# Attention and two MLPs on one core: the second MLP turns raw tokens, and the norm's two factors are applied elsewhere

**Profiler page.** One profiled execution on the slowest core, in us unless ns is written; L12 is line 12 of the kernel. 1 busy time (PEld: TensorE's weight loads), 2 busy tenths in 40 slices (PEclk: granted clock), 3 DMA queues, 4 the chain that ended last, 5 costly groups with the idle time before them and its releaser, 6 DMA issues.

```text
span 739.1 us, 12543 instructions
## 1 busy us (share of the span) xinstructions
PE 713.1 (96%) x4276; PEld 666.1 (90%) x4276; DVE 509.2 (69%) x934; ACT 441.7 (60%) x948; POOL 360.7 (49%) x350
## 2 busy tenths in 40 slices
PE   7999999999999999899999999959999999999998
PEld 5999999999999988799899899848999999999996
DVE  5889889898989896988988888886532322222222
ACT  5888788888888877988887877943311111111110
POOL 6553644445453653878978798765530604000000
PEclk9999999999999999999999999979999999999999
DMA  7122020203120030011001101112210110000002
GB/s 247 34 64 74 26 81 16 80 16 96 30 66 16 2 114 1 1 58 57 27 32 59 57 1 58 57 58 62 109 58 1 58 57 1 1 1 0 1 36 93
DMA packets 18236, 35.19 MB, mean 48 GB/s; under 512 B 1680, under 2 KB 2704, under 8 KB 18064
## 3 DMA queue, kind: packets, MB, share of 16 engines
q1 hardware_dynamic: 17904, 34.02, 14.3%
q10 hardware_dynamic: 288, 0.59, 0.2%
HBM read 32.25 MB, written 2.36 MB: 47 GB/s over the span
## 4 chain that ended last, share of the span: by engine, by line
PE 91%; DVE 4%; ACT 3%; issue 1%; DMA 1%; SPq 0%; DVEq 0%
PE hb L603 32%; PE ob L644 23%; PE sc L504 12%; PE pv_ps L528 10%; PE sc L513 9%; PE misc L477 2%; PE misc L480 1%; DMA qrawA<-in_q 1%; DVE neg_part L888 0%; PE pv_ps L549 0%; PE misc L549 0%; DVE pt_lo L906 0%; ACT den L795 0%; DVE tok L1030 0%; ACT xt_hi L769 0%
## 5 line engine op out<-in xcount | busy, mean ns | idle before, releaser
L603 PE MATMUL hb<-xt_hi,wi_hi 128*128 128x384 f32 x336 | 114.8, 342 | 9.8 <-DVE xt_lo L961 5.2
L603 PE MATMUL hb<-xt_hi,wi_lo 128*128 128x384 f32 x336 | 114.1, 340 | 0.0
L603 PE MATMUL hb<-xt_lo,wi_hi 128*128 128x384 f32 x336 | 113.9, 339 | 0.0
L870 ACT ACTIVATE silu<-hb 128x384 f32<-128x384 f32 x36 | 17.7, 491 | 144.8 <-PE hb L603 144.8
L644 PE MATMUL ob<-wo_hi,gt_hi 128*128 128x512 f32 x252 | 99.8, 396 | 1.4 <-DVE gt_lo L1000 1.4
L644 PE MATMUL ob<-wo_lo,gt_hi 128*128 128x512 f32 x252 | 99.6, 395 | 0.0
L644 PE MATMUL ob<-wo_hi,gt_lo 128*128 128x512 f32 x252 | 99.6, 395 | 0.0
L1071 DVE TENSOR_TENSOR silu<-hb,silu 128x384 f32<-128x384 f32 x36 | 20.1, 558 | 113.7 <-ACT silu L870 113.7
L906 DVE TENSOR_TENSOR pt_lo<-sc,pt_hi 128x384 fp32r<-128x384 f32 x192 | 95.1, 551 | 3.4 <-ACT pt_hi L737 2.1
L737 ACT ACTIVATE pt_hi<-sc 128x384 fp32r<-128x384 f32 x192 | 80.4, 492 | 25.8 <-PE sc L513 22.1
L723 ACT ACTIVATE prob<-sc,neg_max 128x1152 f32<-128x1152 f32 x72 | 89.4, 1242 | 2.9 <-DVE neg_max L894 2.9
(11 more groups left out here) (139 smaller groups left out, 1716.4 us busy)
## 6 DMA issues: line engine op xcount, KB each, us to landing
wraw<-in_moe_w_out SPq DMA_DIRECT2D x7, 1024.0 KB, 5.0
wraw<-in_moe_w_in SPq DMA_DIRECT2D x4, 1024.0 KB, 5.0
wraw<-in_moe_w_gate SPq DMA_DIRECT2D x3, 1024.0 KB, 5.1
wraw<-in_moe_w_val SPq DMA_DIRECT2D x3, 1024.0 KB, 5.1
vrawA<-in_v SPq DMA_DIRECT2D x8, 288.0 KB, 2.7
vrawB<-in_v SPq DMA_DIRECT2D x8, 288.0 KB, 2.9
qrawA<-in_q SPq DMA_DIRECT2D x8, 256.0 KB, 2.7
qrawB<-in_q SPq DMA_DIRECT2D x8, 256.0 KB, 3.5
```

The lines of the kernel that those rows point to most:

```text
L603: ins = nc.tensor.matmul(bank[:, 0:BLOCK], w[i][:, d, col], x[j][:, d, BLOCK * nb:BLOCK * nb + BLOCK], start=d == 0 and n == 0, stop=d == ...
L870: nc.scalar.activation(silu[m % 2], hb[2 * (m % 2)][:, 0:BLOCK], ACT.Silu).then_inc(silu_done, 1)
```

**Old kernel.**

- median of 3 runs: 742.38 us (741.25 to 742.56)
- the profiled execution's own time: 740.86 us
- its span, first to last instruction: 739.1 us
- TensorE busy: 713.1 us, 96%
- VectorE, ScalarE, GpSimd busy: 509.2, 441.7, 360.7 us
- mean granted TensorE clock: 0.992 of full speed

**Computes.**

```python
def _moe_ref(x, w_in, w_out, a, b):            # d_ff = 2048
    h = x @ w_in
    P = a[0] + a[1] * h + a[2] * h**2 + a[3] * h**3
    Q = 1.0 + np.abs(b[0]) * np.abs(h) + np.abs(b[1]) * h**2
    return (P / (Q + 1e-06)) @ w_out

def _moe2_ref(x, w_gate, w_val, w_out, rms_g): # d_ff = 1536
    rms = np.sqrt(np.mean(x * x, axis=-1, keepdims=True) + 1e-06)
    xn = x / rms * rms_g
    g = xn @ w_gate
    silu = g * (1.0 / (1.0 + np.exp(-g)))
    return (silu * (xn @ w_val)) @ w_out
```

**Change tried.**

- `normalise` no longer multiplies the tokens; it ends with the Newton step (`newton_root`). The raw tiles are turned. The channel factor is multiplied onto the turned tile in its PSUM bank (`tokens_scale`, VectorE; channels now lie on partitions, so the factor is a column, `g_col`), and then split as before.
- The token factors become a row: `turn_scales(n)` turns three tiles' factors, broadcast over 128 columns, by TensorE into a PSUM bank; `row_copy(n)` (ScalarE) copies them to `rrow`. In each unit of the second MLP VectorE multiplies gate and value in PSUM by that row, in place, before silu and before the product; the gate as soon as its 12 matmuls are done (`s1_gate`).
- Order between the MLPs: tiles 0 to 2 are turned in units 45 to 47 of the first MLP (`RAW_AT`); unit m=0 follows the second products of tiles 4 and 5; the other turns, products of tiles 6 to 8, squares and roots are spread over m=0 to m=5. `root(2)` (Ln and Exp) stands behind m=4, between silus. The turns share two banks in the order `TURNS`.
- GpSimd splits the last value chunk one unit earlier. `squares` has a buffer of its own; some small buffers are placed elsewhere.
- At the start, chunk 1 of head B goes to `pv_ps` (`prep_bank`) and doesn't wait for the copy of chunk 0, and `kraw` of head B is loaded from SP's queue, behind the q loads. `rms_g` is loaded as a column, 4 bytes apiece, in place of a broadcast.

```diff
+TURNS = [("x", n) for n in range(TILES + 3)] + [("r", 0)] + [("x", TILES + t) for t in (3, 4, 5, 6)] + [("r", 1), ("x", TILES + 7), ("x", TILES + 8), ("r", 2)]
+RAW_AT = {45: 0, 46: 1, 47: 2}
...
-            for dst, src in ((coef_a, a), (coef_b, b), (rms_row, rms_g)):
+            for dst, src in ((coef_a, a), (coef_b, b)):
                 sp.dma_start(dst[:], src.partition_broadcast(P)).then_inc(small, 16)
+            with nc.allow_non_contiguous_dma(reason="one column of 128 factors for each of four blocks"):
+                sp.dma_start(g_col[:], rms_g.rearrange("(k p) -> p k", p=P)).then_inc(small, 16)
...
-                if k >= 10 and c < NC1:
-                    return [(2 * c + 3, k - 10)]
+                first = 9 if c == NC1 - 1 else 10
+                if k >= first:
+                    return [(2 * c + 3, k - first)]
...
+        def prep_bank(x, h, c):
+            if isinstance(h, int) and h == 0 and (x == 0 or c == 1):
+                return first_bank(c)
+            return misc
...
+            def bank_free(turn):
+                j = TURNS.index(turn)
+                if j >= 4:
+                    kind, n = TURNS[j - 2]
+                    if kind == "x":
+                        pe.wait_ge(xt_lo, n + 1)
+                    else:
+                        pe.wait_ge(row_done, n + 1)
+            def turn_scales(n):
+                pe.wait_ge(rms_v, 6 * n + 6)
+                bank_free(("r", n))
+                for j in range(BT):
+                    t = BT * n + j
+                    ins = nc.tensor.transpose(rbank(n)[:, P * j:P * j + P], rfin[:, t:t + 1].to_broadcast([P, P]), ident[:])
+                ins.then_inc(row_t, 1)
...
-                    pe.wait_ge(normed, t + 1)
+                    pe.wait_ge(acc_done, TILES * (NC1 - 1) + t + 1)
...
-            for t in (0, 1, 2):
-                turn_tokens(t, True)
-            first_product(UNITS * NC1)
-            second_product(*left[2])
-            second_product(*left[3])
-            for t in (3, 4):
-                turn_tokens(t, True)
-            second_product(*left[4])
-            turn_tokens(5, True)
-            first_product(UNITS * NC1 + 1)
             for u in range(UNITS * NC1, UNITS * (NC1 + NC2)):
-                if u >= UNITS * NC1 + 2:
-                    first_product(u)
-                if u == UNITS * NC1 + 2:
-                    for t in (6, 7, 8):
-                        turn_tokens(t, True)
+                first_product(u)
+                m = u - UNITS * NC1
+                if m == 0:
+                    turn_scales(0)
+                    second_product(*left[2])
+                if m == 1:
+                    second_product(*left[3])
+                    turn_tokens(3, True)
+                    second_product(*left[4])
+                    turn_tokens(4, True)
+                if m == 2:
+                    turn_tokens(5, True)
+                    turn_tokens(6, True)
+                if m == 3:
+                    turn_scales(1)
+                    turn_tokens(7, True)
+                    turn_tokens(8, True)
+                if m == 5:
+                    turn_scales(2)
...
-            for x in range(2):
-                act.dma_start(kraw[x][:], k[x, 0:1].rearrange("o (p t) d -> p (o t) d", t=KEY_TILES)).then_inc(raw_k[x], 16)
+            act.dma_start(kraw[0][:], k[0, 0:1].rearrange("o (p t) d -> p (o t) d", t=KEY_TILES)).then_inc(raw_k[0], 16)
...
             seed(last)
-            for t in (0, 1, 2):
-                tokens_hi(t, True)
+            root(0)
             g_hi_part(last - 1)
             g_hi_part(last)
             square(4)
             square(5)
+            row_copy(0)
             root(1)
...
                 nc.scalar.activation(gt[0][:, f, BLOCK * nb:BLOCK * nb + BLOCK], silu[m % 2], ACT.Copy).then_inc(g_hi, 1)
+                if m == 0:
+                    square(6)
+                if m == 1:
+                    tokens_hi(3, True)
+                    square(7)
+                    tokens_hi(4, True)
+                    square(8)
+                if m == 2:
+                    tokens_hi(5, True)
+                    tokens_hi(6, True)
+                if m == 3:
+                    row_copy(1)
+                    tokens_hi(7, True)
+                    tokens_hi(8, True)
+                if m == 4:
+                    root(2)
+                if m == 5:
+                    row_copy(2)
...
+            def tokens_scale(t):
+                dve.wait_ge(xt_t, TILES + t + 1)
+                bank = xbank(TILES + t)[:].rearrange("p (d n) -> p d n", d=DK)
+                nc.vector.tensor_tensor(bank, bank, g_col[:].unsqueeze(2).to_broadcast([P, DK, P]), ALU.mult).then_inc(xt_scaled, 1)
...
+                dve.wait_ge(s1_gate, m + 1)
+                dve.wait_ge(row_done, nb + 1)
+                nc.vector.tensor_tensor(gate, gate, rrow[:, col], ALU.mult).then_inc(gate_done, 1)
+                dve.wait_ge(s1_done, u + 1)
+                nc.vector.tensor_tensor(val, val, rrow[:, col], ALU.mult).then_inc(val_done, 1)
+                dve.wait_ge(val_done, m + 1)
                 dve.wait_ge(silu_done, m + 1)
-                nc.vector.tensor_tensor(s, hb[2 * (m % 2) + 1][:, 0:BLOCK], s, ALU.mult).then_inc(g_full, 1)
+                nc.vector.tensor_tensor(s, val, s, ALU.mult).then_inc(g_full, 1)
```

More of the change, by code:

```diff
@@ L101, in build @@
         rms_bias = sbuf(top, "rms_bias", [P, 1])
-        rms_row = sbuf(top, "rms_row", [P, D])
+        g_col = sbuf(top, "g_col", [P, DK])
         ssq = sbuf(top, "ssq", [P, TILES])
@@ L455, in _ @@
                     split_w(order[j], n)
-            for j, n in behind_units(UNITS * NC1) + behind_units(UNITS * NC1 + 1):
-                split_w(order[j], n)
+            split_w(("val", 0), CHUNK - 1)
             for key in order[at[("out2", 0)]:]:
@@ L465, in prep @@
             def prep(x, h, c, late=False):
-                bank = first_bank(c) if is_first(h) and x == 0 else misc
+                bank = prep_bank(x, h, c)
                 if not (is_first(h) and x == 0):
-                    pe.wait_ge(prep_evac, h * (2 * NCH) + (NCH * x + c))
+                    pe.wait_ge(prep_evac, h * (2 * NCH) + (NCH * x + (0 if is_first(h) and c == 1 else c)))
+                    if is_first(h) and c == 1:
+                        pe.wait_ge(q_split[0], 2)
                 if c < 2:
@@ L673, in _ @@
                     turn_tokens(t, False)
+                if u in RAW_AT:
+                    turn_tokens(RAW_AT[u], True)
                 for c, t in behind(u, 0):
@@ L838, in _ @@
                     g_hi_part(u - 2)
-                if u == last:
-                    root(0)
                 for t in TURNED_AT.get(u, ()):
@@ L844, in _ @@
                     seed(u - 1)
+                if u in RAW_AT:
+                    tokens_hi(RAW_AT[u], True)
                 for c, t in behind(u - 1, 0):
@@ L854, in _ @@
             square(5)
+            row_copy(0)
             root(1)
-            square(6)
-            square(7)
-            for t in (3, 4):
-                tokens_hi(t, True)
-            square(8)
-            root(2)
-            tokens_hi(5, True)
             for m in range(UNITS * NC2):
@@ L1037, in _ @@
                     g_lo_part(u - 2)
-                if u == last - 1:
-                    mean_square(0)
-                if u == last:
-                    normalise(0)
+                if u in RAW_AT:
+                    tokens_scale(RAW_AT[u])
                 for t in TURNED_AT.get(u, ()):
@@ L1045, in _ @@
                     activation1(u - 1)
+                if u in RAW_AT:
+                    tokens_lo(RAW_AT[u], True)
                 for c, t in behind(u, 0):
                     accumulate(c, t, c == 0)
+            mean_square(0)
             accumulate(NC1 - 1, 4, False)
             activation1(last)
-            for t in (0, 1, 2):
-                tokens_lo(t, True)
+            newton_root(0)
             g_lo_part(last - 1)
@@ L1074, in _ @@
                 if m == 0:
-                    normalise(2)
+                    newton_root(1)
+                    accumulate(NC1 - 1, 6, False)
                 if m == 1:
-                    for t in (6, 7, 8):
-                        tokens_lo(t, True)
+                    accumulate(NC1 - 1, 7, False)
+                    tokens_scale(3)
+                    tokens_lo(3, True)
+                    accumulate(NC1 - 1, 8, False)
+                    tokens_scale(4)
+                    tokens_lo(4, True)
+                if m == 2:
+                    tokens_scale(5)
+                    tokens_scale(6)
+                    tokens_lo(5, True)
+                    tokens_lo(6, True)
+                if m == 3:
+                    tokens_scale(7)
+                    tokens_scale(8)
+                    tokens_lo(7, True)
+                    tokens_lo(8, True)
+                    mean_square(2)
+                if m == 4:
```

(1 more changed line is left out.)

64 lines of the change are left out of this document (31 added, 33 removed).

**Outcome.** New time over old: 0.9843, so faster.

| | before | after |
|---|---|---|
| median of 4 runs each | 742.47 us (741.25 to 743.25) | 730.55 us (730.08 to 731.66) |
| the profiled execution's own time | 740.86 us | 730.53 us |
| its span | 739.1 us | 728.7 us |
| mean granted TensorE clock | 0.992 | 0.998 |

The ratio is 0.9843, 95% interval 0.9826 to 0.986: 11.9 us less in the medians, 10.4 in the spans of the two profiled executions. The profiled execution of the kernel before is none of its four runs and is faster than each of them. The forecast was 731.0. The terms of the sum fit less well than the sum, as the trace shows.

A forecast was written before the change was run, and what follows sets the result against it. TensorE, busy 96% of the span, was taken to bound the kernel, with gains only where it waits or runs slowly. Handover 10.3 plus start 1.1 gave 11.4 us off the median 742.38: 731.0, range 728.4 to 736.0.

The forecast's parts named there:

- Up to the first product of the second MLP: Units 45 to 47 walked through: the second MLP's first product starts at 485.2 instead of 493.07, after a 0.5 us wait.
- Rival (a): Tail of the first MLP slower than walked, as VectorE and ScalarE alternate there: 736; chance 0.13.
- From there to the end of m=6: TensorE's walk through the second MLP's first units: from 485.2 to 528.6, where m=6 ended at 538.92 before.
- scales(2): Turn of the factors of tiles 6 to 8 after m=5: wants root and Newton, about 524.0, and is done at 524.4.
- Root(2): Ln and Exp between silu 4 and 5: two more table loads, 2.6 us of ScalarE, the first before scales(2).
- the Newton step: VectorE's small operations behind root(2), before scales(2): taken to be done at about 524.0.
- Rival (b): Table switches cost more than their load, 1.3 us more before scales(2), or Square needs loads too: 732.3 to 733.6; chance 0.09.
- The rest of the second MLP: Units m=7 to 35: VectorE's two added products per unit are covered and cost nothing; without cover 22 us.
- rival (c): Second MLP slows as VectorE's in-place PSUM products hold up TensorE's writes: 754 at twice the break-even; chance 0.05.
- The start: Chunk 1 to `pv_ps` and `krawB` on SP's queue: `pt_hi` begins earlier, 1.1 us gained, bounds 0 and 1.5.
- handover: Between the two MLPs: 13.8 us lost before, 10.3 us of it gained by the end of m=6.
- Rival (d): TensorE's clock stays low anyway, since the new waits add up: 3.1 us back, 734; chance 0.05.

The follow-up runs named there:

- late_raw: The changed kernel with tiles 0 to 2 turned, scaled and split behind the second products of tiles 4 and 5, still raw: 738.96 us, ratio 0.9953.
- tables: The changed kernel with one table load for both Ln and Exp ahead of `root(2)`: 730.96 us, ratio 0.9823 to the kernel before.
- late_scales2: The changed kernel with `turn_scales(2)` and `row_copy(2)` one unit later, in m=6 instead of m=5: 727.29 us, ratio 0.979 to the kernel before.
- no_rows: The changed kernel without the products by the token factor from m=12 on: 732.19 us, ratio 0.9857 to the kernel before.
- placement: The kernel before with its buffers at the changed kernel's SBUF addresses and `rms_row` loaded later: 740.28 us, ratio 0.9965.
- no_start: The changed kernel with both edits at the start undone: 734.69 us, ratio 0.9894 to the kernel before.

**Why the prediction was right, and which of its terms were not.**

**What bounds it.** Right. TensorE bounds it, and everything gained lies where TensorE waited, ran at the low clock, or (unforeseen) ran its matmuls at a slightly slower pace.

**Up to the first product of the second MLP.** Right, to half a microsecond. From unit 45 to that product the kernel before takes 27.32 us; forecast 19.45 (485.2 - 465.75), measured 19.01 (481.14 - 462.13). The wait for lo(2) is 0.24 (0.5 forecast), the clock stays at 1.00 there, and `tokens_scale` is 689 ns (0.60 to 0.69). late_raw shows that this term hangs on the early turns. Rival (a) is out.

**From there to the end of m=6.** Here the step failed that had scales(2) ready at "about 524.0", that is 0.1 us late. Forecast 43.4 us (528.6 - 485.2), measured 48.66 (529.80 - 481.14). Of the 5.3 us, 3.0 are the longer wait (3.10 for 0.1), 1.6 the clock that fell behind it (5.75 for 4.18), 0.2 turn 8, and the rest small transposes at 0.5 to 0.6 instead of 0.3 to 0.44. The cause is in two terms of the walk. Root(2) was given one load and took two. And the Newton step was priced by its time with GpSimd idle, at a place where the prediction itself has GpSimd splitting weights. tables shows that correcting the first alone gives nothing; late_scales2 shows that the slot was wrong by one unit, and that this is all it took. So the term is 5.5 instead of 10.3 in the profile, and 10.05 with the slot corrected (5.5 + 4.55): the mechanism was right, its size off by one wait.

**Tables.** Rival (b) named the right place for a partly wrong reason. Its price, 1.3 us more before scales(2), is that of the load that came; but it came because Ln and Exp were served from two sets, not as a cost beside each load: Ln runs at 519.31, right behind the load that ended at 519.30. The drain that the Trainium skill puts beside each load (ScalarE: Activation LUTs, "What ACT_TABLE_LOAD costs") isn't seen here. Squares between silus took no load.

**The rest of the second MLP.** The new products cost nothing, as said (no_rows); rival (c) is out. But "nothing" missed the 2.4 us that the addresses of the buffers gave, for which the prediction had "the moved small buffers change no order". They changed no order; they changed the pace (placement).

**The start.** 1.1 us forecast, 1.6 in the profiles (0.75 of it from `qrawA`, where the sum had 0.4), 4.1 to 4.5 in the medians. The term was right for a profile without a lost race and at full clock, and too small against the medians. It had neither the race at 6.4 us, which the one profile read had won, nor a low clock at the start, which no_start shows at 2.0 us; their shares in the medians are open.

**Attention's end.** 1.1 us came from the race at the division, which no edit touches. Only the moment of its start has moved. It is luck of the order of 0.05 us, and not there in each run: late_scales2, tables and no_rows have the same attention code, and in their profiles the division takes 1.82 to 1.87 us again.

**The sum.** Start 1.6, attention's end 1.1, handover 5.5, the pace outside it 2.3 (0.97 + 1.3): 10.5 by rounded terms against a measured 10.4 in the spans and 11.4 forecast. The time came out at 0.5 us from the forecast, since a term too large by 4.8 stood beside others that were missing or too small; that closeness is luck. The 1.5 us by which the medians differ more than the profiles belong to the executions' scatter, and no trace assigns them. Rival (d) was right in kind at one place, 1.6 of its 3.1 us.

**What to carry to other kernels.**

Early turning of raw data, with the factors applied behind, pays because the work moves to where TensorE is busy anyway; ask of each small result behind it (here three factors per partition) by what chain it comes, and leave it a whole unit of slack: the 3.1 us stand here cost the wait and then 1.6 us by the clock. Price an operation by its row under the load that it will meet, the tiny ones too: 0.16 us was 1.25 beside GpSimd. Look at more than one profile of a kernel before pricing a term of 1 or 2 us: one trace shows one outcome of each race, and of the clock. Where two engines begin within some 0.1 us of each other (0.01 to 0.08 here) in a profile, read the row as one of two outcomes, and take its price as uncertain by the whole length of the other's instruction.

**What the runs showed of the hardware.**

- VectorE's instructions with two SBUF tensors and GpSimd's tensor_tensor exclude each other for a whole instruction: 0.76 and 2.14, or 2.14 and 1.53, by who was 0.01 to 0.03 us earlier. With one operand in PSUM, 384 columns took 565 ns and 512 took 689 on average. The Trainium skill says this of the port pair that both use (SBUF — State Buffer, "SBUF: two separate sides"), and the rows agree. The rows add how small a lead decides, and that operations on 3 columns took 1.25 us instead of 0.16 beside GpSimd's splits.
- The SBUF addresses of buffers change the pace of matmuls of 512 columns from 2.80 to 2.76 us for twelve, 2.4 us of 742 in all. Which address matters is open.
- A wait of 3.1 us on TensorE was followed by a granted clock of 0.90 and 0.75 in the two stretches around and behind it, one of 1.96 by none under 1.00. At the start the same waits (1.71 and 0.81 us) were followed by 1.00 in one execution (before) and by 0.50 from 15 to 21 us in another (no_start), which cost 2.0 us.
